# First chunk of a recurrent attention written out ahead of the loop, with a reordered prelude and loads paced by TensorE's steps

### Which function is being tuned?

```python
# attention: B, H, S, D = 4, 8, 768, 48
for t in range(S):
    cur = einsum('bhd,bhe->bhde', u[None] * kt, vt)
    y[:, :, t] = einsum('bhd,bhde->bhe', rt, state + cur)
    state = w[None, :, :, None] * state + einsum('bhd,bhe->bhde', kt, vt)
# soft mixture of experts: N, D, E, F = 3072, 384, 8, 1024, 4 slots each
logits = x @ phi
d = softmax of logits over the tokens;  slot_input = d.T @ x
slot_out[e] = relu(slot_input[e] @ w1[e]) @ w2[e]
x = softmax of logits over the slots @ slot_out
# feed-forward: d_ff = 2048
out = relu(x @ w_in) ** 2 @ w_out
```

### What does the change do?

The tensor engine's first chunk is written out ahead of the loop (`first`) without slot logits, gather, the turns of logits and weights, and the x turns of a unit before the first; the loop starts at the second chunk. What had to be cleared for those steps (x_t, most of x_sb, lg_sb, p_sb, disp) is cleared no more; y_ps, inc_ps and a bank of score_ps are written by products with the identity on TensorE instead of by ScalarE. state_a is cleared by GpSimd instead of VectorE, and phi_sb, ones and acc by VectorE after the first mask. The loads of u move from SyncE to ScalarE's queue, those of phi from ScalarE's queue to SyncE's, behind unit 1. The first keys are loaded before the first rows. After the first few loads, SyncE sends those of the next units only when TensorE has finished given steps: rows three units ahead after the next unit's scores, keys four ahead after the front of the outputs, values two ahead after their back. This holds for eight steps of a loop written out; then two units' loads follow unpaced, and from the fourth chunk on the loop is as before.

```diff
--- before.py
+++ after.py
@@ -225,8 +225,8 @@
         x_cleared = sem("x_cleared")
         room_cleared = sem("room_cleared")
         rows_cleared = sem("rows_cleared")
+        keys_cleared = sem("keys_cleared")
         rows_cleared_late = sem("rows_cleared_late")
-        ps_cleared = sem("ps_cleared")
         const_step = sem("const_step")
         vchain = sem("vchain")
         powers_done = sem("powers_done")
@@ -328,9 +328,6 @@
             sp.wait_ge(cleared, 1)
             for half, rows in enumerate(HEAD_ROWS):
                 sp.dma_start(w_sb[rows, :], w_t[half]).then_inc(decay_in, 16)
-            for half, rows in enumerate(HEAD_ROWS):
-                sp.dma_start(u_sb[rows, :], u.rearrange("(a h d) -> h d a", h=2, d=D)[half],
-                             allow_slow_non_contiguous=True).then_inc(u_in, 16)
 
             def load_rows(c, hp):
                 n = HP * c + hp
@@ -366,20 +363,49 @@
                 part = slice(KE // 2 * half, KE // 2 * (half + 1))
                 sp.dma_start(w2_of(e)[:, part], w2[e].rearrange("(p k) d -> p k d", p=P)[:, part]).then_inc(w2_in[e], 16)
 
-            for hp in range(2):
-                load_rows(0, hp)
-                load_keys_first(hp)
-            for hp in range(HP):
-                load_rows(*later(0, hp, 2))
-                load_keys(*later(0, hp, 2))
-                load_vals(0, hp)
-            for hp in range(HP):
-                load_rows(*later(1, hp, 2))
-                load_keys(*later(1, hp, 2))
-                load_vals(1, hp)
-                if hp >= 2:
-                    load_w1(0, hp - 2)
-            with sp.Fori(2, CH - 1) as c:
+
+            def load_phi():
+                sp.wait_ge(cleared, 2)
+                for odd in range(2):
+                    for half, rows in enumerate(HEAD_ROWS):
+                        sp.dma_start(phi_sb[odd][rows], phi.rearrange("(a h d) s -> h d a s", h=2, d=D)[half ^ odd]
+                                     ).then_inc(phi_in, 16)
+
+            sp.wait_ge(keys_cleared, 1)
+            load_keys_first(0)
+            load_rows(0, 0)
+            load_vals(0, 0)
+            load_keys_first(1)
+            load_rows(0, 1)
+            load_keys(0, 2)
+            load_rows(0, 2)
+            load_vals(0, 1)
+            load_keys(0, 3)
+            for m in range(2 * HP):
+                sp.wait_ge(score_mm, m + 2)
+                load_rows(*later(0, m, 3))
+                if m == 2 * HP - 1:
+                    load_w1(0, 1)
+                sp.wait_ge(y_front, LEAD + m)
+                load_keys(*later(0, m, 4))
+                if m == 2 * HP - 2:
+                    load_w1(0, 0)
+                sp.wait_ge(y_mm, m + 1)
+                load_vals(*later(0, m, 2))
+                if m == 1:
+                    load_phi()
+            load_w1(1, 0)
+            load_vals(2, 2)
+            load_rows(2, 3)
+            load_w1(1, 1)
+            load_keys(3, 0)
+            load_vals(2, 3)
+            load_rows(3, 0)
+            load_w1(2, 0)
+            load_keys(3, 1)
+            load_rows(3, 1)
+            load_w1(2, 1)
+            with sp.Fori(3, CH - 1) as c:
                 for hp in range(HP):
                     load_rows(*later(c, hp, 2))
                     load_keys(*later(c, hp, 2))
@@ -437,8 +463,6 @@
                 steps[0] += 1
                 pool.wait_ge(const_step, steps[0])
 
-            nc.gpsimd.memset(rows_t[32:64, 2:HP], 0.0).then_inc(rows_cleared_late, 1)
-            pool.wait_ge(rows_cleared_late, 1)
             chained(nc.gpsimd.memset(ident[:, :], 0.0))
             chained(nc.gpsimd.affine_select(out=ident[:, :], in_=ident[:, :], compare_op=ALU.not_equal, fill=1.0,
                                             base=0, pattern=[[-1, P]], channel_multiplier=1))
@@ -454,6 +478,9 @@
                                (slice(SECOND // 2, SECOND), slice(D, SECOND))):
                 own = slice(rows.start, rows.stop) if rows.start != SECOND // 2 else cols
                 chained(nc.gpsimd.tensor_copy(swap[rows, cols], ident[rows, own]))
+            nc.gpsimd.memset(rows_t[32:64, 2:HP], 0.0).then_inc(rows_cleared_late, 1)
+            pool.wait_ge(rows_cleared_late, 1)
+            nc.gpsimd.memset(state_a[:, :, :, :], 0.0).then_inc(x_cleared, 1)
 
             def times_keys(c, hp):
                 n = HP * c + hp
@@ -512,11 +539,9 @@
         def _(sc):
             sc.wait_ge(cleared, 1)
             nc.scalar.activation(small[:, 4:8], small[:, 0:4], ACT.Exp)
-            sc.wait_ge(cleared, 2)
-            for odd in range(2):
-                for half, rows in enumerate(HEAD_ROWS):
-                    sc.dma_start(phi_sb[odd][rows], phi.rearrange("(a h d) s -> h d a s", h=2, d=D)[half ^ odd]
-                                 ).then_inc(phi_in, 16)
+            for half, rows in enumerate(HEAD_ROWS):
+                sc.dma_start(u_sb[rows, :], u.rearrange("(a h d) -> h d a", h=2, d=D)[half],
+                             allow_slow_non_contiguous=True).then_inc(u_in, 16)
 
             def copy_ya(n, hp):
                 sc.wait_ge(y_mm, n + 1)
@@ -619,15 +644,16 @@
             nc.scalar.activation(powers_n[:, :, :].rearrange("p a (h e) -> p a h e", e=D),
                                  x_ps[:, :].rearrange("p (a h e) -> p a h e", h=2, e=SECOND)[:, :, :, 0:D],
                                  ACT.Copy).then_inc(powers_n_done, 1)
-            clear(y_ps[:, :], 2 * BANK).then_inc(ps_cleared, 1)
-            clear(inc_ps[:, :], 2 * BANK).then_inc(ps_cleared, 1)
-            for i in range(2):
+            second_queries(0, 0)
+            copy_first_keys(0)
+
+            def clear_scores(i):
                 clear(scores[i][:, :, :, :].rearrange("p h b t -> p (h b t)"), BANK).then_inc(room_cleared, 1)
-            copy_first_keys(0)
-            second_queries(0, 0)
+
+            clear_scores(0)
             second_queries(0, 1)
             copy_first_keys(1)
-            clear(x_t[:, :, :, :].rearrange("p a b t -> p (a b t)"), HP * B * P).then_inc(x_cleared, 1)
+            clear_scores(1)
             chunk(0, True)
             chunk(1, False)
             with sc.Fori(2, CH - 1) as c:
@@ -728,11 +754,8 @@
             nc.vector.memset(small[:, 0:4], 0.0)
             nc.vector.memset(u_sb[:, :], 0.0)
             nc.vector.memset(w_sb[:, :], 1.0).then_inc(cleared, 1)
-            nc.vector.memset(rows_t[32:64, 0:2], 0.0)
-            nc.vector.memset(keys_first[32:64, :], 0.0).then_inc(rows_cleared, 1)
-            for odd in range(2):
-                last = nc.vector.memset(phi_sb[odd][:, :, :], 0.0)
-            last.then_inc(cleared, 1)
+            nc.vector.memset(keys_first[32:64, :], 0.0).then_inc(keys_cleared, 1)
+            nc.vector.memset(rows_t[32:64, 0:2], 0.0).then_inc(rows_cleared, 1)
             chained(nc.vector.memset(powers[0:PAIR, :, :, SUB:SUB + 1], 1.0))
 
             ve.wait_ge(decay_in, 2 * 16)
@@ -742,6 +765,9 @@
             chained(last)
             for i in range(LOGS):
                 n = 2 ** i
+                if i == LOGS - 1:
+                    ve.wait_ge(u_in, 2 * 16)
+                    nc.vector.tensor_tensor(uw[0:PAIR, :], u_sb[0:PAIR, :], w_sb[0:PAIR, :], ALU.mult).then_inc(uw_done, 1)
                 nc.vector.tensor_tensor(
                     powers[0:PAIR, :, :, SUB + 1 + n:SUB + 1 + 2 * n], powers[0:PAIR, :, :, SUB + 1:SUB + 1 + n],
                     powers[0:PAIR, :, :, SUB + n:SUB + n + 1].broadcast_to([PAIR, 2, HP, n]), ALU.mult)
@@ -754,8 +780,6 @@
                     last.then_inc(powers_done, 1)
                     ve.wait_ge(powers_done, 1)
 
-            ve.wait_ge(u_in, 2 * 16)
-            nc.vector.tensor_tensor(uw[0:PAIR, :], u_sb[0:PAIR, :], w_sb[0:PAIR, :], ALU.mult).then_inc(uw_done, 1)
             for hp in range(2):
                 ve.wait_ge(keys_first_in[hp], 32)
                 nc.vector.tensor_tensor(keys[hp][0:PAIR], keys_first[0:PAIR, hp],
@@ -763,15 +787,6 @@
                                         ALU.mult).then_inc(k_first, 1)
             nc.vector.memset(keys_n[:, :, :, :, D:SECOND], 0.0).then_inc(gap_cleared, 1)
             nc.vector.tensor_tensor(w_128[0:PAIR, :], powers[0:PAIR, 0, :, P], powers[0:PAIR, 0, :, P], ALU.mult)
-            nc.vector.memset(state_a[:, :, :, :], 0.0).then_inc(x_cleared, 1)
-            nc.vector.memset(x_sb[:, :, 0:DM], 0.0)
-            nc.vector.memset(x_sb[:, :, DM:XC], 1.0)
-            for tile in (lg_sb, p_sb, disp):
-                nc.vector.memset(tile[:, :], 0.0)
-            nc.vector.memset(ones[:, :], 1.0)
-            nc.vector.memset(acc[:, :], 0.0)
-            nc.vector.memset(OLD_PEAK, FAR).then_inc(x_cleared, 1)
-
             def copy_yb(n, hp):
                 ve.wait_ge(y_mm, n + 1)
                 nc.vector.tensor_copy(x_t[0:PAIR, hp, :, SUB:P],
@@ -845,6 +860,13 @@
 
             ve.wait_ge(const_step, MASKS)
             mask_scores(0, 0)
+            for odd in range(2):
```

(58 more changed lines are left out.)

### What does the profiler show before the change?

How to read it: one execution, slowest core, us unless ns; L and a number is a source line. 1 busy time by engine, 2 the same in 40 slices (tenths; PEclk the granted TensorE clock), 3 DMA queues, 4 the chain that set the end, 5 groups by cost and what they waited for, 6 DMA issues and landing times.

```text
span 385.1 us, 13067 instructions
## 1 busy us (share of the span) xinstructions
PE 365.4 (95%) x5260; PEld 328.2 (85%) x5260; DVE 243.9 (63%) x445; ACT 204.2 (53%) x389; POOL 58.8 (15%) x81
## 2 busy tenths in 40 slices
PE   1697999999999999999999999999999999999996
PEld 1586888888887345799999999999999999999996
DVE  7644777776776632788765657655666575566662
ACT  3633656666643113786665555555655555565552
POOL 6633554554500400000000000000000000000000
PEclk9998999999999999999999999999999999999999
DMA  5825999999994999300020002000200020002002
GB/s 128 252 63 171 299 316 339 339 320 321 374 369 157 376 419 393 133 2 1 0 83 0 3 2 82 0 0 0 82 0 0 0 82 0 0 0 82 2 0 82
DMA packets 21781, 50.72 MB, mean 132 GB/s; under 512 B 3776, under 2 KB 14784, under 8 KB 21376
## 3 DMA queue, kind: packets, MB, share of 16 engines
q1 hardware_dynamic: 20928, 50.34, 38.2%
q10 hardware_dynamic: 832, 0.10, 0.2%
HBM read 45.71 MB, written 4.72 MB: 131 GB/s over the span
## 4 chain that ended last, share of the span: by engine, by line
PE 93%; DVE 2%; issue 2%; POOL 1%; SPq 1%; DMA 1%; DVEq 0%; POOLq 0%
PE out_ps L1268 50%; PE score_ps L993 6%; PE h_ps L1250 6%; PE turn_ps L984 3%; PE y_ps L1025 3%; PE inc_ps L1003 3%; PE y_ps L1020 3%; PE wide L1179 3%; PE wide L1204 3%; PE x_ps L1011 2%; PE inc_ps L1050 2%; PE out_ps L1287 2%; PE inc_ps L1056 1%; PE wide L1231 1%; DVE acc L829 1%
## 5 line engine op out<-in xcount | busy, mean ns | idle before, releaser
L1268 PE MATMUL out_ps<-w_lo,act_hi 128*128 128x384 f32 x372 | 125.0, 336 | 0.0
L1268 PE MATMUL out_ps<-w_hi,act_hi 128*128 128x384 f32 x372 | 124.6, 335 | 0.0
L1268 PE MATMUL out_ps<-w_hi,act_lo 128*128 128x384 f32 x372 | 124.3, 334 | 0.0
L952 DVE TENSOR_TENSOR act<-relu_h 128x512 f32<-128x512 f32 x96 | 66.4, 692 | 72.0 <-ACT relu_h L700 71.9
L700 ACT ACTIVATE relu_h<-h_ps 128x512 f32<-128x512 f32 x96 | 57.5, 599 | 87.4 <-PE h_ps L1250 87.4
L1268 PEld LDWEIGHTS out_ps<-w_lo,act_hi 128*128 128x128 f32 x372 | 69.8, 188 | 3.8
L1268 PEld LDWEIGHTS out_ps<-w_hi,act_lo 128*128 128x128 f32 x372 | 69.9, 188 | 0.0
L1268 PEld LDWEIGHTS out_ps<-w_hi,act_hi 128*128 128x128 f32 x372 | 69.8, 188 | 0.0
L957 DVE TENSOR_TENSOR act_lo<-act,act_hi 128x512 fp32r<-128x512 f32 x96 | 66.5, 692 | 4.6 <-ACT act_hi L703 1.0
L703 ACT ACTIVATE act_hi<-relu_h 128x512 fp32r<-128x512 f32 x96 | 60.7, 633 | 3.9
L1250 PE MATMUL h_ps<-mix_t,gin 128*128 (+1 forms) x96 | 37.2, 391 | 0.1
(11 more groups left out here) (180 smaller groups left out, 438.0 us busy)
## 6 DMA issues: line engine op xcount, KB each, us to landing
w_sb<-in_w SPq DMA_DIRECT2D x16, 768.0 KB, 6.1
w_room<-in_w SPq DMA_DIRECT2D x8, 768.0 KB, 8.6
rows_t<-in_rk_t SPq DMA_DIRECT2D x48, 96.0 KB, 4.6
vals<-in_rkv_n SPq DMA_DIRECT2D x24, 192.0 KB, 3.9
keys_in<-in_rkv_n SPq DMA_DIRECT2D x22, 192.0 KB, 4.8
out_dram<-y_sb SPq DMA_DIRECT2D x5, 768.0 KB, 3.6
w_early<-in_w SPq DMA_DIRECT2D x4, 768.0 KB, 8.3
w_w<-in_w SPq DMA_DIRECT2D x4, 768.0 KB, 7.2
```

Of the source, the lines that this page charges most:

```text
L952: nc.vector.tensor_tensor(act[f % 2][:, :], relu_h[f % 2][:, :], relu_h[f % 2][:, :], ALU.mult).then_inc(act_done, 1)
L1268: last = nc.tensor.matmul(out_ps[t][:, 0:DM], a[f % 4][:, tok], w[:, f], start=(f == 0 and i == 0), stop=(f == NF - 1 and i == 2))
```

### How long did it take before?

| | |
|---|---|
| median of 3 runs | 386.52 us (384.71 to 387.98) |
| profiled execution: its time / its span | 386.8 us / 385.1 us |
| TensorE busy over the span | 365.4 us (95%) |
| VectorE, ScalarE, GpSimd busy | 243.9, 204.2, 58.8 us |
| 15 to 20 us: TensorE busy, DMA share | 4.06 of 5.00 us, 0.72 |
| 28.0 to 34.3 us: TensorE busy, granted clock | 4.42 of 6.30 us, 0.85 |
| 43.1 to 59.6 us (one chunk): TensorE busy, DMA share | 15.75 of 16.50 us, 0.99 |

### What was expected?

TensorE's order of work was taken as the bound where the change acts. Prelude 3.5 plus first chunk 5.8 makes 9.3 us, less about 1 given back: 8.3, so 386.5 - 8.3 = 378.2 us, range 373.5 to 384.5.

### What happened to the run time?

Slower: a run takes 1.2% more time than it did.

| | before | changed |
|---|---|---|
| median, 6 runs each | 385.28 us (384.56 to 387.98) | 389.24 us (387.29 to 393.09) |
| ratio | | 1.0118, interval 1.0085 to 1.0152 |
| profiled span | 385.1 us | 387.0 us |
| TensorE busy | 365.4 us | 367.8 us |

A forecast was written before the change was run, and what follows sets the result against it.

The forecast's parts named there:

- The prelude: Before the first chunk: removing ScalarE's clear of x_t moves unit 1's scores from 16.84 to about 13, winning 3.5 us.
- The first chunk: From unit 1's scores to the next chunk: without work on a nonexistent chunk, about 16 us instead of 21.8.
- the half a us by which each unit was to be stretched: In the first chunk: each unit expected to be stretched by half a us.
- Less about 1 given back in the second chunk: Second chunk: about 1 us of the 9.3 us won is lost again, leaving 8.3.
- the 1.88 us of the trace before: Stall without a named cause in the kernel before; loop code met for the first time was expected to stall so again.
- Behind it nothing shrinks: After the second chunk: no further change in time, so 386.5 - 8.3 = 378.2 us.
- The other side named: Paced loads land late at ten units, 1 us each; TensorE idles, its clock falls, prelude wins nothing: about 389 us.

### Why was the prediction wrong?

The kernel took 389.24 us where 378.2 were forecast; the ratio to the kernel before is 1.0118 (1.0085 to 1.0152). The time won at the head was there: in the traces the second of the six chunks starts 9.7 us earlier. The next seven units (four make a chunk) lost 10.8 us again. The main cause is that TensorE, once ahead, was stopped for its supply. It had to load its own instructions a second time, since the first chunk is written out and the loop's first pass is new code as well. And the new schedule of the loads (another order, sent only behind steps of TensorE, expert weights later) brought its data late. Behind these stops the granted clock fell. TensorE in the traces, us:

| | second chunk, before | changed | next three units, before | changed |
|---|---|---|---|---|
| length | 16.48 | 21.25 | 12.76 | 18.83 |
| busy, same products | 15.73 | 16.44 | 12.35 | 16.69 |
| idle | 0.75 | 4.81 | 0.41 | 2.14 |
| granted clock | 1.00 | 1.00 | 1.00 | 0.73 |

Each of the two parts is enough by itself to make a kernel slower than before, and of the kernels run only the one without both gained:

- With the first chunk written out and nothing else changed, the kernel before took 394.16 us against 385.02 (ratio 1.0261).
- With the new schedule of the loads alone it took 392.20 us against 383.91 (ratio 1.0204).
- With the changed kernel's loads sent by free buffers again, and the chunk still written out, it took 388.45 us against 383.91 (ratio 1.0110). So the loads alone don't explain the loss.
- With the loop put back as well, it took 382.60 us against 385.02 (ratio 0.9956).

The changed kernel with the loop put back and the new schedule kept was not run, so how its loss divides between the two is read from its trace alone. Step by step, the prediction fared so:

- **The prelude: right.** It was to win 3.5 us. The scores of unit 1 moved from 16.84 to 12.23 us, 4.6.
- **The first chunk: right in size, in part by luck.** It was to end about 9.3 us earlier, and ended 9.7 earlier (28.89 against 38.60 us). From unit 1's scores on it took 16.7 us, where about 16 were expected. But some 2 us of the lead are clock that the profiled execution of the kernel before happened to lose there. And the half a us by which each unit was to be stretched was put down to values sent late. In the trace TensorE waits for no data there: its idle times are 3.0 us at "issue", 1.30 and 0.99 of them inside runs of products without a wait. With loads by free buffers the first chunk was no shorter (its units 1 to 4 started at 14.69, 18.36, 23.21 and 30.48 us), and stops of 1.31, 0.99 and 2.03 us stood in it.
- **"Less about 1 given back in the second chunk": the step that failed.** The prediction put the loop code met for the first time at one more stall like the 1.88 us of the trace before, and the whole second chunk at 1 us. The second chunk gave back 4.8 us (21.25 instead of 16.48 us for the same 594 products). The loop's instructions, five packets of 16 KB on the DMA queue q8, now come there and not in the first chunk; one stop for them took 1.50 us. The rest of the idle time is mostly data that came late: 1.72 us for values and 1.09 us for ScalarE's copy of outputs, which came late itself, most likely because rows did (GpSimd waited 9.3 us for rows in this chunk). With the chunk written out alone, where the data came in time, the second chunk lost 8.6 us (25.03 us), nearly all of its idle time being stops for instructions. The 1.88 us in the trace before were the hint: they stood in the middle of a run of products, and ended 1.53 us after a packet of instructions had landed.
- **"Behind it nothing shrinks": the second step that failed.** The next three units lost 6.1 us (18.83 instead of 12.76). Rows took 10.4 us to land instead of 5.0, TensorE waited 2.07 us for a step of ScalarE, and at a granted clock of 0.73 the same 458 products were busy 4.3 us longer. With the new schedule of the loads alone in the kernel before, the same stretch took 19.2 us. That the weights, held back and sent in a bunch, did this is not shown: with the weights sent earlier and the pacing kept, rows still took 9.4 us to land, and the kernel 389.99 us against 383.91 (ratio 1.0167).
- **The other side named: the time met by luck, half wrong in its reason.** It said 389 us by paced loads that land late at each of ten units, a clock that falls, and a prelude that wins nothing. Late rows and a fallen clock are in the trace. But the prelude won its part, and the loads are not the whole reason, as above.

The two costs don't add. The likely reason, argued from the traces and not tried, is that while TensorE waits for data its next packets land: with late data the second chunk of the changed kernel had 1.50 us in stops of over 0.6 us for instructions, with the loads by free buffers 3.4.

What stays open: why the kernel with loads by free buffers loses as much in its timed runs as the one with the new schedule, while its profiled execution, the fastest of five, ends 1.2 us ahead of the kernel before (unit 23 at 115.87 against 117.08 us). Its second chunk took 23.41 us: 3.4 of the 6.9 us lost there are idle time, and 3.5 are busy time at a granted clock of 0.85. Its mean granted clock was 0.988 to 0.992 in these runs, where the kernel before stood at 1.00 beside it; but the faster kernel with the loop put back had 0.987 to 0.996 too. How much of a loss is clock, behind stalls, wasn't tried by itself.

The Trainium skill, "Runtime: NRT & Kernel Launch", section "Instruction fetch mechanics", says that instructions come in blocks of 16 KiB (256 instructions), and the trace agrees: q8 moved 0.08 MB in 5 packets. The same section calls the crossing of a block mostly hidden. Here it isn't: the stops were up to 2.24 us long. It also says that kernels prefer full unrolling where possible. No run here is fully unrolled; one chunk written out beside a loop that stays cost 2.6%.

### What carries over to other kernels?

Work at the head of a loop that does nothing in its first pass isn't free to peel: the peeled copy is new code, and the loop's first pass must be loaded all the same. Count the instructions of the engine that bounds the kernel (here about 1,190 for a chunk, 595 products and as many weight loads, in five packets) and read from the trace what a first pass costs against the second, before you duplicate the body. Compare passes at the same granted clock. In the trace, idle time called "issue" in the middle of identical products without a semaphore, beside packets on the instruction queue, is the sign; see whether it ends just behind such a packet. A wait that is seen removed without any gain means that another limit lay right behind it.

### What did the runs show of the hardware?

- First-pass code ran at about one 16 KB packet in 4 to 5 us: 9 packets over the 39 us of the changed kernel's first two chunks (11.0 to 50.14 us). Code already run had no such limit: with the loop put back, a chunk of about five packets' worth took 16.44 us with one packet loaded.
- The longer stalls for instructions were 0.66 to 2.24 us each. In seven traces there are 20 of 0.6 us or more within the first two chunks, and each ends 1.26 to 1.60 us after a packet on the instruction queue has landed. I had not expected a straight run of products, without any branch, to be held up by its own instructions.
- In the changed kernel, with products with the identity from 1.60 us on, TensorE was at its fast level for the first scores: 32 products took 1.10 us at 9.21 us, where they took 1.99 at 12.90 us before. With the same products and the loop kept, the profiled run had a granted clock of 0.51 from 10 to 15 us all the same, so they don't ensure it.
- The granted clock fell to its lower level behind stretches with much idle time of TensorE. In the changed kernel this was after 28.89 to 51.70 us with 18.00 us busy. With loads by free buffers it was after 18.00 to 31.50 us with 8.93 us busy, and with the chunk written out alone after 36.20 to 41.40 us with 3.04 us busy. But with the weights earlier and the pacing kept, 14.56 us busy from 30.00 to 49.32 us left it at 1.00, so such idle time doesn't always bring it. The same 458 products were busy for 16.69 us at a mean of 0.73 and for 12.35 us at 1.00.
- Rows of 96 KB landed in 10.4 us from 50 to 73 us, while six loads of 768 KB went out within 11.5 us of each other, from 44.59 us on; before, where each of those loads was followed by the small ones of one unit, in 5.0. With the large loads moved earlier and the pacing kept it was still 9.4, so their bunching alone isn't shown to be the cause.
